# Second MoE of a fused attention, soft-MoE and top-1-MoE kernel: GpSimd takes a share of the setup, the first unit's order changes, expert 1's loads wait for the gather

### Which function is being tuned?

```python
logits = x @ w_gate                       # (3072, 8)
expert_idx = np.argmax(logits, axis=1)
probs = softmax(logits)
gate_w = probs[np.arange(N), expert_idx]
for e in range(E):
    mask = expert_idx == e
    xe = x[mask]
    h = np.maximum(xe @ w1[e], 0.0)
    out[mask] = gate_w[mask, None] * (h @ w2[e])
```

### What was edited?

Six things: hh and hl are allocated ahead of the one-hot matrices instead of after them (a wait of the DVE for the stored coefficients comes with it); GpSimd makes the first 2 of 6 groups of OB (8 of 24 columns of tiles); expert 1's two loads are issued once the first gather has landed; GpSimd splits the last quarter of expert 0's w2; in PE's order the second gather's turn, the sort of the gates and hidden 1 stand between products of unit 0's second tile; ACT rectifies unit 1 before it fetches the G of unit 2.

```diff
--- before.py
+++ after.py
@@ -1158,9 +1158,7 @@
     w2h = sb(st, "w2h", [P, 2, WSIZE], F32R)
     w2l = sb(st, "w2l", [P, 2, WSIZE], F32R)
     HC = FC * 2 * P
-    work = sb(st, "work", [P, TT * (P + 3 * MAXT)], F32R)
-    OB = work[:, 0:TT * P].rearrange("p (t b) -> p t b", b=P)
-    OW = work[:, TT * P:].rearrange("p (t w b) -> p t w b", w=3, b=MAXT)
+    hh, hl = [sb(st, n, [P, 4, HC // 4], F32R) for n in ("hh", "hl")]
     Cg = sb(st, "Cg", [P, 2, P])
     CgT = sb(st, "CgT", [P, 2 * P], F32R)
     src1 = sb(st, "src1", [P, 2], I32)
@@ -1201,7 +1199,10 @@
     tr_f = sb(st, "tr_f", [1, MAXU])
     OA = spare[:, D:D + TT * MAXT].rearrange("p (t b) -> p t b", b=MAXT)
     sf = sb(st, "sf", [P, 3, MAXT])
-    hh, hl = [sb(st, n, [P, 4, HC // 4], F32R) for n in ("hh", "hl")]
+
+    work = sb(st, "work", [P, TT * (P + 3 * MAXT)], F32R)
+    OB = work[:, 0:TT * P].rearrange("p (t b) -> p t b", b=P)
+    OW = work[:, TT * P:].rearrange("p (t w b) -> p t w b", w=3, b=MAXT)
 
     CW = FC * D // W2CH
     raw = mem[:, 0, :]
@@ -1260,6 +1261,12 @@
     act_passed = sem("act_passed")
     dve_passed = sem("dve_passed")
     pool_step = sem("pool_step")
+    places_known = sem("places_known")
+    hot_first = sem("hot_first")
+    tokens_hot = sem("tokens_hot")
+    w2_last = sem("w2_last")
+
+    HOTG = 2
 
     def column(t):
 
@@ -1314,6 +1321,9 @@
         sp.wait_ge(experts_known, 1)
         for r in range(2):
             e = entry(sp, r, 0)
+            if r:
+
+                sp.wait_ge(gathered, 32)
             load_v1(sp, e, r)
             load_v2(sp, e, w2l[:, r, :].bitcast(F32), v2_loaded[r])
         used = count(sp)
@@ -1336,6 +1346,11 @@
         pool.sem_inc(y_quarter, 4)
         pool.sem_inc(y_scaled, 2)
         pool.wait_ge(c_stored, 16)
+        pool.wait_ge(places_known, 1)
+        for t in range(HOTG * REP):
+            ins = nc.gpsimd.tensor_scalar(OB[:, t, :], col[:], ab[:, 1, t:t + 1], None, ALU.is_equal)
+            if t % REP == REP - 1:
+                ins.then_inc(hot_first, 1)
         pool.wait_ge(src_ready, 1)
 
         def gather(u, turned):
@@ -1358,8 +1373,15 @@
                                              in_offset=bass.IndirectOffsetOnAxis(ap=index[:, i:i + 1], axis=0)
                                              ).then_inc(gathered, 16)
 
-        for u in range(2):
-            gather(u, u)
+        gather(0, 0)
+
+        pool.wait_ge(v2_loaded[0], 16)
+        last = chunk(W2CH - 1)
+        nc.gpsimd.tensor_copy(w2h[:, 0, last], w2l[:, 0, last].bitcast(F32)).then_inc(w2_last, 1)
+        pool.wait_ge(w2_last, 1)
+        nc.gpsimd.tensor_tensor(w2l[:, 0, last], w2l[:, 0, last].bitcast(F32), w2h[:, 0, last].bitcast(F32),
+                                ALU.subtract).then_inc(w2_last, 1)
+        gather(1, 1)
         pool.wait_ge(rt_ready, 1)
         pool.wait_ge(dst_ready, 1)
         used, total = count(pool), all_tiles(pool)
@@ -1400,9 +1422,15 @@
         def sort(which, cols):
             for t in range(TT):
                 if t % REP == 0:
-                    if which.start == 0 and t:
-                        busy(1)
-                    pe.wait_ge(hot_done, t // REP + 1)
+                    if which.start == 0 and t == 0:
+                        pe.wait_ge(tokens_hot, 1)
+                    g = t // REP
+                    if g < HOTG:
+                        pe.wait_ge(hot_first, g + 1)
+                    else:
+                        if which.start == 0:
+                            busy(1)
+                        pe.wait_ge(hot_done, g - HOTG + 1)
                 mm = pe.matmul(Sp[:, cols], OB[:, t, :], OW[:, t, which].rearrange("p a b -> p (a b)"),
                                start=(t == 0), stop=(t == TT - 1))
             mm.then_inc(sorted_done, 1)
@@ -1477,7 +1505,7 @@
             pe.wait_ge(y_scaled, u * 2 + (i + 1))
             for fc in range(FC):
                 if between and fc in between:
-                    between[fc](1)
+                    between[fc]()
                 if i == 0 and fc % 2 == 0:
                     pe.wait_ge(hid_low, u * 4 + (fc // 2 + 1))
                     pe.wait_ge(w2_low, rank * W2CH + (fc * D // CW + 1))
@@ -1516,16 +1544,24 @@
 
         first = halves_of(entry(pe, 0, 2))
         tile(0, 0, 0, *first)
-        tile(0, 1, 0, *first, between={2: fold_parts, 5: fold_sums})
-        turn(1)
-        pe.wait_ge(gates_hot, 1)
-        sort(slice(1, 3), slice(MAXT, 3 * MAXT))
-        with pe.If(used > 2):
-            with pe.Fori(2, used) as r:
-                fold_parts(r)
-                fold_sums(r)
-        pe.wait_ge(g_low, used * 2 + (used < 2) * 2)
-        hidden(1)
+
+        def sorted_gates():
+
+            turn(1)
+            pe.wait_ge(gates_hot, 1)
+            sort(slice(1, 3), slice(MAXT, 3 * MAXT))
+
+        def second_hidden():
+
+            with pe.If(used > 2):
+                with pe.Fori(2, used) as r:
+                    fold_parts(r)
+                    fold_sums(r)
+            pe.wait_ge(g_low, used * 2 + (used < 2) * 2)
+            hidden(1)
+
+        tile(0, 1, 0, *first, between={1: lambda: fold_parts(1), 3: lambda: fold_sums(1), 5: sorted_gates,
+                                       7: second_hidden})
         units = entry(pe, 0, 1)
         with pe.If(units > 1):
             with pe.Fori(1, units) as j:
@@ -1598,18 +1634,28 @@
         high_in_place(0, 1)
         for q in range(4):
             relu(0, q)
-            if q < 2:
-                high_in_place(0, q + 2)
+            if q == 0:
+                high_in_place(0, 2)
+
+        act.wait_ge(w2_high, W2CH - 1)
+        act.wait_ge(w2_last, 1)
+        act.sem_inc(w2_high, 1)
         nc.scalar.copy(Gall[:, 0, :], Gst[:].bitcast(F32)).then_inc(g_kept, 1)
         fold(1)
         with act.If(used > 2):
             with act.Fori(2, used) as r:
                 fold(r)
+        turned_out(1)
         act.wait_ge(rt_ready, 1)
         e1, e2 = [act.value_load(tr[0:1, i:i + 1], min_val=0, max_val=NE - 1) for i in (1, 2)]
         act.wait_ge(g_low, used * 2 + (used < 2) * 2)
         act.sem_inc(act_passed, 1)
         act.wait_ge(g_kept, 1)
+        fetch(e1)
+        for q in range(4):
+            relu(1, q)
+
+        fetch(e2)
 
         def next_unit(u, ahead):
 
@@ -1631,8 +1677,6 @@
                 nc.scalar.copy(w2h[:, bass.ds(rank & 1, 1), chunk(ch)].rearrange("p a f -> p (a f)"),
                                raw[:, chunk(ch)]).then_inc(w2_high, 1)
 
-        fetch(e1)
-        next_unit(0, e2)
         act.wait_ge(v1_loaded[1], 16)
         for ch in range(W2CH):
             high_in_place(1, ch)
@@ -1721,12 +1765,15 @@
         step(v.tensor_scalar(pos_i[:], pos[:], -1.0, None, ALU.add))
         v.tensor_scalar(ab_i[:, 0, :], pos_i[:], 7, None, ALU.logical_shift_right)
         step(v.tensor_scalar(ab_i[:, 1, :], pos_i[:], P - 1, None, ALU.bitwise_and))
-        step(v.tensor_copy(ab[:], ab_i[:]))
-
+        v.tensor_copy(ab[:], ab_i[:]).then_inc(places_known, 1)
+        dve.wait_ge(places_known, 1)
+
+        dve.wait_ge(c_stored, 16)
         step(v.tensor_tensor(OA, ab[:, 0, :].unsqueeze(2).to_broadcast([P, TT, MAXT]),
                              col[:, 0:MAXT].unsqueeze(1).to_broadcast([P, TT, MAXT]), ALU.is_equal))
-        v.tensor_tensor(OW[:, :, 0, :], OA, tok[:].unsqueeze(2).to_broadcast([P, TT, MAXT]), ALU.mult)
-        for t in range(0, TT, REP):
+        v.tensor_tensor(OW[:, :, 0, :], OA, tok[:].unsqueeze(2).to_broadcast([P, TT, MAXT]), ALU.mult
+                        ).then_inc(tokens_hot, 1)
+        for t in range(HOTG * REP, TT, REP):
             v.tensor_tensor(OB[:, t:t + REP, :], ab[:, 1, t:t + REP].unsqueeze(2).to_broadcast([P, REP, P]),
                             col[:].unsqueeze(1).to_broadcast([P, REP, P]), ALU.is_equal).then_inc(hot_done, 1)
 
@@ -1778,8 +1825,12 @@
         rest_in_place(0, 0)
         for q in range(4):
             low(0, q)
-            if q < 3:
+            if q < 2:
                 rest_in_place(0, q + 1)
+
+        dve.wait_ge(w2_low, W2CH - 1)
+        dve.wait_ge(w2_last, 2)
+        dve.sem_inc(w2_low, 1)
         dve.wait_ge(r_exp, 1)
         step(v.tensor_reduce(gate[:], E2[:], AX, ALU.add))
         step(v.tensor_scalar(gate[:], gate[:], EPS, None, ALU.add))
```

### Where does the old version spend its time?

The page is one execution under the profiler, slowest core; times in us unless marked ns, Lnnn a source line. Parts: engine busy times, 40 slices in busy tenths (PEclk is TensorE's granted clock), DMA queues, the critical chain, the costliest instruction groups (busy, mean ns, idle before and its releaser), DMA issues.

```text
span 460.1 us, 9233 instructions
## 1 busy us (share of the span) xinstructions
PE 434.4 (94%) x3054; PEld 361.1 (78%) x3055; DVE 239.7 (52%) x789; ACT 212.7 (46%) x418; POOL 201.8 (44%) x170
## 2 busy tenths in 40 slices
PE   8899999999999997999968988979999999999994
PEld 7699999999999995643336857668888888888883
DVE  6467677777677763656001867255333233333344
ACT  2578878788878762412100025363333332332233
POOL 3999888888888700020001011124333333333322
PEclk9989999999999998999999988979999999999999
DMA  8699897977666204999996496011111111112111
GB/s 235 265 415 372 327 394 295 378 264 269 213 246 227 67 2 154 381 394 410 392 387 188 145 388 251 2 36 59 55 57 57 57 57 57 56 35 57 53 49 13
DMA packets 27222, 89.21 MB, mean 194 GB/s; under 512 B 3280, under 2 KB 3280, under 8 KB 27184
## 3 DMA queue, kind: packets, MB, share of 16 engines
q1 hardware_dynamic: 23664, 78.47, 45.7%
q0 software_dynamic: 3360, 9.83, 6.8%
q10 hardware_dynamic: 160, 0.42, 0.4%
HBM read 80.85 MB, written 8.13 MB: 193 GB/s over the span
## 4 chain that ended last, share of the span: by engine, by line
PE 82%; DMA 7%; DVE 5%; POOL 2%; issue 2%; ACT 1%; ACTq 0%; SPq 0%; DVEq 0%; POOLq 0%
PE O L404 16%; PE Yq L1487 11%; PE Yq L1489 11%; PE Yq L1488 11%; PE PT L386 8%; PE S L377 5%; PE S L376 5%; DMA ext<-in_moe_w 4%; PE Gp L1425 3%; PE XTp L819 3%; PE Lp L938 2%; PE Up L828 1%; DMA Cg<-c_rows,src_i 1%; PE Sp L1406 1%; DMA q_raw<-in_q 1%
## 5 line engine op out<-in xcount | busy, mean ns | idle before, releaser
L461 ACT ACTIVATE shared<-shared,nm 128x256 f32<-128x256 f32 (+1 forms) x192 | 83.7, 484 | 33.1 <-DVE nm L564 33.1
L404 PE MATMUL O<-V,PTs 128*128 128x65 f32 x704 | 90.8, 271 | 0.3 <-ACT PTs L487 0.3
L404 PEld LDWEIGHTS O<-V,PTs 128*128 128x128 f32 x704 | 87.4, 193 | 1.4 <-ACT PTs L487 0.7
L564 DVE CUSTOM_DVE_ANT_0 shared<-S,TA 128x256 f32<-128x256 f32 (+1 forms) x192 | 68.7, 395 | 36.5 <-PE S L377 34.0
L1487 PE MATMUL Yq<-w2h,hh 128*128 x208 | 85.1, 409 | 2.6 <-DVE hl L1768 2.6
L1488 PE MATMUL Yq<-w2l,hh 128*128 x208 | 83.0, 399 | 0.0
L1489 PE MATMUL Yq<-w2h,hl 128*128 x208 | 83.0, 399 | 0.0
L1768 DVE SCALAR_TENSOR_TENSOR hl<-Gp,hh 128x512 fp32r<-128x512 f32 x56 | 38.3, 688 | 44.1 <-ACT hh L1575 44.1
L336 POOL TENSOR_TENSOR kl<-k_raw,kh 128x1632 fp32r<-128x1632 f32 x15 | 55.1, 3676 | 9.4 <-ACT kh L471 9.3
L386 PE MATMUL PT<-ident,shared 128*128 128x128 f32 x352 | 55.5, 276 | 0.1
L376 PE MATMUL S<-kh,qs 128*128 128x256 f32 (+1 forms) x180 | 53.4, 319 | 1.9 <-POOL kl L336 1.9
(11 more groups left out here) (240 smaller groups left out, 571.2 us busy)
## 6 DMA issues: line engine op xcount, KB each, us to landing
mem<-in_moe_w SPq DMA_DIRECT2D x9, 2048.0 KB, 10.8
ext<-in_moe_w SPq DMA_DIRECT2D x6, 2048.0 KB, 19.5
k_raw<-in_k SPq DMA_DIRECT2D x15, 816.0 KB, 7.1
q_raw<-in_q SPq DMA_DIRECT2D x15, 768.0 KB, 5.1
V<-in_v SPq DMA_DIRECT2D x16, 715.0 KB, 4.5
xmem<-in_moe_w SPq DMA_DIRECT2D x2, 2048.0 KB, 10.8
w2l<-in_moe_w SPq DMA_DIRECT2D x2, 2048.0 KB, 18.1
w2h<-in_moe_w SPq DMA_DIRECT2D x1, 2048.0 KB, 18.6
```

What stands on the lines that cost most here:

```text
L404: mm = pe.matmul(O[grp % 2][:, at:at + VC], PTs[:, par, (h * kbs + kb) * P:(h * kbs + kb + 1) * P], V[:, buf, h, vb, :], start=(n == 0), s ...
L461: nc.scalar.activation(Pb[:, par, h, 0:width(g)], Pb[:, par, h, 0:width(g)], ACT.Exp, bias=nm[:, par, h:h + 1], scale=-1.0).then_inc(exp_d ...
L564: v.tensor_tensor_reduce(Pb[:, par, h, 0:w], S[par][h][:, 0:w], tab, -SCALE, HUGE, ALU.add, ALU.min, nm[:, par, h:h + 1]).then_inc(biased, 1)
```

### How fast was the old version?

| | before |
|---|---|
| median of 3 runs (lowest to highest) | 462.51 us (461.81 to 463.84) |
| the profiled execution: its time / its span | 461.84 us / 460.1 us |
| mean granted TensorE clock of it | 0.976 of full |
| PE busy | 434.4 us (94%) |
| DVE / ACT / POOL busy | 239.7 (52%) / 212.7 (46%) / 201.8 us (44%) |
| chain that ended last, by engine | PE 82%, DMA 7%, DVE 5%, POOL 2%, issue 2%, ACT 1% |
| first instruction of the sort / of the fold of expert 0 / of tile 0 | 264.52 / 268.91 / 281.38 us |
| issues of the four expert loads of 2 MB, from | 259.43, 259.92, 261.12, 263.51 us |

### What was predicted before the run?

The prediction took PE to bound the second MoE, so that savings between 262 and 310 us last to the end. Its terms, 2.5 + 2.3 + 2.2 = 7.0 us off 462.5, gave 455.5 us, range 452.8 to 459.3 us.

### Faster or slower?

New time over old: 0.9889, so faster.

The changed kernel takes 458.18 us (median of 4 runs, 457.49 to 458.41) where the kernel before takes 463.17 us (461.81 to 464.73): ratio 0.9889, 95% interval 0.9853 to 0.9925. It is 5.0 us faster; 7.0 us were forecast (455.5 us, range 452.8 to 459.3 us).

The account below looks back on a forecast made before the run.

Parts of the forecast that it names:

- First term: Start of unit 0: DVE sheds two of six one-hot groups, expert 1's loads no longer hit the gather; gain 2.5 us.
- strongest rival: One-hot stage slowdown and late expert 1 load eat all terms and 2 us more: 464.5 us; over 0.5% slower 0.04.
- The other half of the term: Start of unit 0: expert 1's loads no longer fall on the first gather's last stretch; part of the 2.5 us.
- Second term: Gap ahead of unit 1: a product of unit 0 covers 0.7 us, ACT's later fetch the rest; 2.3 us.
- Third term: Products after the gap ahead of unit 1: 14 to 17 run at full speed, 0.24 instead of 0.43 us; 2.2 us.
- Costs: Unit 0's start: POOL's quarter done by 279.5 us; expert 1's first load, about 3 us later, lands just before its fold.

Follow-up runs that it names:

- GpSimd's probes: The kernel before, with added comparisons and subtractions on GpSimd into an unused tile while it is idle; 462.07 us, one run.

### Why was the prediction right in direction and range, and high by 2 us?

The kernel became 5.0 us faster (463.17 to 458.18 us, ratio 0.9889, interval 0.9853 to 0.9925) where 7.0 us were forecast. That the two lie close is in part luck: one forecast gain was a loss of several us, and one gain that was not forecast nearly made up for it.

**The main causes of the measured gain** are three. The new order of PE and ACT around unit 0's second tile: in a version whose one-hot columns all stay on the DVE, the old order took 456.4 instead of 452.5 us, 3.9 us (4.6 us by the ratios to the kernel before). The place of hh and hl, the high and low halves of the hidden values: a round of the loop over units took 12.11 instead of 12.37 us with nothing but their places changed, 3.3 us over the kernel. The holding back of expert 1's loads until the first gather has landed: without it the ratio was 0.9841 instead of 0.9775, 3.1 us, in a version in which GpSimd makes no one-hot columns and splits no part of w2, but only 0.9807 instead of 0.9781, 1.2 us and within the noise, where it splits its quarter as in the changed kernel. Against them stands GpSimd's third of the one-hot columns: with those groups back on the DVE the kernel took 452.5 us (ratio 0.9781 instead of 0.9889), so it costs 5.0 us. Together that is between -3.4 and -6.0 us (an order of 3.9 or 4.6, loads of 1.2 or 3.1), beside -5.0 us measured: the direction of each term is shown, but no size to better than about 1 us.

**First term, unit 0 starts 2.5 us earlier: wrong, and this is the step that failed.** The prediction took two of six DVE groups away and never priced the eight comparisons that GpSimd makes in their place; the sort waits for them. They took 7.93 us in the trace of the changed kernel (0.59 us each with the DVE quiet, which would be 4.7 us for eight, and up to 1.79 us beside its large two-input operations). PE waited 2.78 and 1.79 us for them, with nothing to do, and its clock fell: the last five of the sort's six groups took 6.1 us at a granted clock of 0.50, where with all groups on the DVE the whole sort took 3.9 us at 1.00. So the sort ended near 275 instead of 269 us, and unit 0 started at 284.62 instead of 281.38 us, 3.2 us later instead of 2.5 us earlier. A price could be had: the prediction used a GpSimd rate (3676 ns for 1632 values) for the split of w2, but not for the one-hot columns. By that rate eight comparisons of 128 values come to 2.3 us, which is too low as well; small operations of GpSimd need a row of their own size. The prediction's strongest rival, 464.5 us, did name that GpSimd and the DVE slow each other and that PE would then run at half clock, but gave this no price of its own.

The other half of the term, the held-back loads, had the right mechanism. With all one-hot columns on the DVE the gather landed 3.3 us after its second issue with the loads held back and 5.7 us with the loads issued at once, which was worth 1.2 to 3.1 us. In the changed kernel itself the gather, issued at 277.63 us, had landed when the loads went out at 280.21 us and PE did not wait for it; what it would have cost there to issue the loads at once was not run.

**Second term, the gap ahead of unit 1, 2.3 us: right.** The forecast was that a product of unit 0 behind hidden 1, and ACT rectifying before it fetches, would cover PE's wait of 2.6 us. From the first product of unit 0 to that of unit 1 it took 21.74 us before and 19.45 us after, 2.29 us less (about 0.25 us of it from the shorter products). Both halves of the argument are needed: with only ACT's fetch put back ahead of the rectifying, PE waited 1.8 us for the low half and the kernel took 1.7 us more.

**Third term, the clock, 2.2 us: right, with a spread.** The forecast was that without the gap the products behind it run at the full clock. They took 0.43 us before and 0.23 us after; the stretch from unit 1's first product to the hidden product of unit 2 shrank from 8.50 to 5.85 us, 2.65 us, of which some 0.1 us is the shorter product (24 of 5.3 ns). The prediction counted 14 to 17 slow products, the trace of before has 12 and a transpose. How long the clock stays low differs between executions: with the old order that stretch took 7.35 us with the places exchanged, 7.40 us with the one-hot columns on the DVE and 8.67 us with the pad, so the term is worth 1.5 to 2.8 us.

**Costs: small, as forecast.** GpSimd's quarter of the split of w2 made no difference (452.5 us with it, 451.7 us without). Expert 1's first load held nothing up: it was issued at 280.21 us, so it came later by far more than the 3 us forecast, but it landed 8.3 us after that, 3 us ahead of its fold at 291.49 us, which had become later too.

**Missing: the place of hh and hl.** The prediction passed over the exchanged allocations, as if an address could not matter. Each of the 624 products with w2 took 5.3 ns less (0.26 us a round of 48), 3.3 us in all. It is the start modulo 64 bytes that counts, relative to the other operand: a pad of 32 bytes ahead of hh in the kernel before gave rounds of 12.12 us, a shift of 64 bytes left them at 12.35 us. The padded kernel took 458.0 us (ratio 0.9894, 0.9860 to 0.9928), as little as the changed one, from one line.

What the chain of waits could have shown: the failed step was a sum of what an engine is relieved of, without the sum of what the other is given. The forecast range held because errors of +5.7 us (3.2 + 2.5) and of -3.3 us nearly cancelled.

The version without GpSimd's one-hot groups and without its quarter of the split, with the new order, the new places and the held-back loads, took 451.7 us (ratio 0.9775, 0.9746 to 0.9804), less than both kernels.

Left open: how much the places are worth in the median. The kernel with nothing but the places exchanged had the ratio 0.9950 (0.9924 to 0.9976), that with the 32-byte pad 0.9894 (0.9860 to 0.9928), though their rounds are equal. The two profiled executions put the difference ahead of the stage: from the matmuls that count the tokens of each expert to the end the exchanged one took 200.6 us and the padded one 201.4 us (204.0 us before), and it was the padded one that reached them 1.5 us earlier. These matmuls start between 254.9 and 256.9 us over all profiled kernels, which do the same work up to there, so the 0.67 us by which the changed kernel is ahead there lie within that spread; what makes the spread is not shown.

### What carries over to other kernels?

When work moves to another engine, price it on that engine, at its own operation size and with what runs beside it, and lay it against the first wait for its result; relief of the old engine is only half of the sum. A wait of PE costs its gap and can cost the products at the low clock behind it as well (here after waits of 2.5 us and more), so filling a gap with work that has to be done anyway can pay twice. In a loop bound by PE, compare the start addresses of the moving and the stationary operand modulo 64 bytes: here a pad of 32 bytes took 2% off each round (12.37 to 12.12 us).

### What did the runs show of the hardware?

Matmuls of 128x512 float32r values run back to back took 5.3 ns less each (12.37 to 12.11 us a round of 48, full clock) when the stationary operand (hh, hl) and the moving one (w2h, w2l) started at the same offset within 64 bytes, 0 or 32; with offsets 0 and 32, either way round, they took the longer time. No other offsets were tried, and the profile doesn't show where in the engine the time goes.

GpSimd and the DVE slow each other in both directions. A comparison of 128x128 on GpSimd took 0.59 us alone and up to 1.79 us beside DVE operations with two inputs of 1008 values; six one-hot groups of the DVE took 3.69 us alone and 4.82 us beside GpSimd's probes; the DVE's split of a quarter of w2 took 2.21 instead of 1.21 us beside GpSimd's subtraction, and that 3.38 instead of 2.37 us. The Trainium skill's page "SBUF — State Buffer" (section "SBUF: two separate sides") says that GpSimd and a DVE operation with two SBUF inputs lock one pair of ports in turn for a whole instruction. The first comparison of the changed kernel agrees with that: it began 0.16 us into a DVE operation of 1.21 us and ended 0.48 us behind it. The second does so only in part: it took 1.79 us, where the rest of the DVE's operation (0.80 us) and a comparison alone (0.59 us) come to 1.39 us.

A DMA gather of 256 short rows landed 5.7 us after its second issue started with four 2 MB loads issued ahead of it, and 3.3 us after it with only expert 0's second load still under way. PE's waits of 2.78 and 1.79 us for GpSimd, within 5 us, were followed by the level of half speed for 6.1 us (granted clock 0.50, 268.9 to 275 us), and the wait of 2.6 us ahead of unit 1 in the kernel before by 5.7 us of it (303.1 to 308.8 us). PE's wait of 1.8 us left the clock at its full level in one run (products of 0.23 us behind it), and one of 2.5 us, after a hold-up of 0.5 us shortly before, was followed by the level of half speed (0.43 us, 1.2 GHz) for about 3 us.
